# Strassen-Winograd MLP: weight sums to VectorE, their low parts to GpSimd, T sums two pairs ahead

## The diff under test

VectorE now forms the weight sums S1 to S4 (`add_s`) and GpSimd their low parts (`low_s`); before it was the other way round. The T sums of the next block are formed in pairs 5 and 6 of the block before it (T1 and T3, then T2 and T4), in tiles `t_full` that have a place of their own, over the expert weights `wqk_raw`, whose load waits for the last T split. The second layers of pairs 0 and 1 both run before the first Strassen pair. ScalarE rounds the second-layer weights right after the high part of a hidden tile. GpSimd's `join` calls stand in pairs 2 to 4.

```diff
--- before.py
+++ after.py
@@ -856,6 +856,7 @@
         return [w1_raw[:, 2 * k + f, 2 * d:2 * d + 2, :] for f in range(2) for d in range(2)]
 
     def sync_program(sp):
+        sp.wait_ge(t_split, 3 * MLP_BLKS)
         load_expert_weights(sp)
 
     def tensor_program(pe):
@@ -892,12 +893,8 @@
             product(banks[1][:, left], g, A12, "B21")
             pe.wait_ge(t1_split, n + 1)
             product(banks[1][:, right], g, S1, T1).then_inc(five_ready, 1)
-            if g == DIRECT:
-                pe.wait_ge(hidden_done, 2 * DIRECT - 1)
             product(banks[2][:, left], g, S4, "B22").then_inc(three_ready, 1)
             pe.wait_ge(t_split, 3 * n + 3)
-            if g == DIRECT:
-                pe.wait_ge(hidden_done, 2 * DIRECT)
             product(banks[3][:, left], g, S3, T3)
             product(banks[3][:, right], g, A22, T4).then_inc(first_done, 1)
 
@@ -929,11 +926,12 @@
         direct(1, 1, right).then_inc(right_half_done, 1)
         direct(1, 0, left).then_inc(direct_done, 1)
         direct(1, 1, left).then_inc(first_done, 1)
-        for f in range(2):
-            second(0, f)
+        for g in range(DIRECT):
+            for f in range(2):
+                second(g, f)
         for g in range(DIRECT, LASTG + 1):
             first(g)
-            if g % PAIRS > 0:
+            if g > DIRECT and g % PAIRS > 0:
                 for f in range(2):
                     second(g - 1, f)
             if g % PAIRS == PAIRS - 1:
@@ -991,6 +989,7 @@
                 return
             act.wait_ge((c12_done, c2_done)[f], nth(g))
             nc.scalar.activation(hid_h[f][:], c_full[f][:], ACT.Relu).then_inc(high_done, 1)
+            round_second(2 * g + f)
             act.wait_ge(high_done, 2 * nth(g - 1) + f + 1)
             nc.scalar.activation(c_full[f][:], c_full[f][:], ACT.Relu).then_inc(relu_done, 1)
 
@@ -998,6 +997,8 @@
             if of == T1:
                 act.wait_ge(t1_added, n + 1)
             else:
+                if n > 0:
+                    act.wait_ge(first_done, PAIRS * n)
                 act.wait_ge(t_added, 3 * n + (2, 2, 3)[of - 1])
             nc.scalar.activation(moving(n, of)[0], combined(n, of), ACT.Copy
                                  ).then_inc(t1_rounded if of == T1 else t_rounded, 1)
@@ -1019,24 +1020,23 @@
         relu(1, 0)
         round_second(2)
         round_t(0, T1)
-        round_a(3)
         relu(1, 1)
         round_second(3)
+        round_a(3)
         round_s(3)
         copy_one(2)
         for g in range(DIRECT + 1, LASTG + 2):
             n, k = g // PAIRS, g % PAIRS
             begins = k == 0 and g <= LASTG
             if begins:
-                round_t(n, T2)
-                round_t(n, T3)
+                for of in (T2, T3, T4):
+                    round_t(n, of)
             relu(g - 1, 0)
-            round_second(2 * g - 2)
+            if not begins:
+                round_a(g + 1)
+            relu(g - 1, 1)
             if begins:
-                round_t(n, T4)
-            round_a(g + 1)
-            relu(g - 1, 1)
-            round_second(2 * g - 1)
+                round_a(g + 1)
             round_s(g + 1)
             if g <= LASTG:
                 copy_one(g)
@@ -1050,15 +1050,22 @@
                 nc.scalar.activation(wvg_h[:], wvg_raw[:], ACT.Copy).then_inc(wvg_rounded, 1)
 
     def vector_program(dve):
-        def low_s(g):
+        def add_s(g):
             if g > LASTG:
                 return
-            s = g % 2
-            low = w_l[s][:, S1:S4 + 1, :, :].rearrange("p a d n -> p (a d n)")
-            dve.wait_ge(s_rounded, nth(g))
-            nc.vector.tensor_tensor(low, s_full[s][:].rearrange("p a d n -> p (a d n)"),
-                                    w_h[s][:, S1:S4 + 1, :, :].rearrange("p a d n -> p (a d n)").bitcast(F32),
-                                    ALU.subtract).then_inc(s_split, 1)
+            a11, a12, a21, a22 = raw_parts(g % PAIRS)
+            to = {a: s_full[g % 2][:, a - S1, :, :] for a in (S1, S2, S3, S4)}
+            at = 4 * nth(g - 1)
+            if g >= 2:
+                dve.wait_ge(first_done, g - 1)
+            if g < PAIRS:
+                dve.wait_ge(w_in[g // 2], 16 * (DT + 1))
+            nc.vector.tensor_tensor(to[S1], a21, a22, ALU.add).then_inc(s_added, 1)
+            nc.vector.tensor_tensor(to[S3], a11, a21, ALU.subtract).then_inc(s_added, 1)
+            dve.wait_ge(s_added, at + 1)
+            nc.vector.tensor_tensor(to[S2], to[S1], a11, ALU.subtract).then_inc(s_added, 1)
+            dve.wait_ge(s_added, at + 3)
+            nc.vector.tensor_tensor(to[S4], a12, to[S2], ALU.subtract).then_inc(s_added, 1)
 
         def add_u2(g):
             dve.wait_ge(one_copied, nth(g))
@@ -1105,9 +1112,9 @@
                 dve.wait_ge(right_half_done, 1)
             if of == T2:
                 dve.wait_ge(t_added, 3 * n + 1)
+            if of == T3 and n > 0:
+                dve.wait_ge(t_split, 3 * n)
             if of == T4:
-                if n > 0:
-                    dve.wait_ge(first_done, PAIRS * n)
                 dve.wait_ge(t_added, 3 * n + 2)
             for d in range(2):
                 to = combined(n, of)[:, d, :]
@@ -1126,7 +1133,6 @@
             if of == T1:
                 dve.wait_ge(t1_rounded, n + 1)
             else:
-                dve.wait_ge(t_added, 3 * n + 3)
                 dve.wait_ge(t_rounded, 3 * n + of)
             nc.vector.tensor_tensor(low, combined(n, of), high.bitcast(F32), ALU.subtract
                                     ).then_inc(t1_split if of == T1 else t_split, 1)
@@ -1148,31 +1154,33 @@
 
         low_hidden(0, 0)
         low_hidden(0, 1)
-        for of in (T3, T2, T4):
+        add_s(2)
+        for of in (T3, T2, T4, T1):
             add_t(0, of)
-        low_s(2)
         low_t(0, T2)
-        add_t(0, T1)
         low_hidden(1, 0)
         low_t(0, T1)
+        add_s(3)
+        low_hidden(1, 1)
         low_t(0, T3)
         low_t(0, T4)
-        low_hidden(1, 1)
-        low_s(3)
         add_u2(2)
         first_row(2)
         second_row(2)
         for g in range(DIRECT + 1, LASTG + 2):
             n, k = g // PAIRS, g % PAIRS
             begins = k == 0 and g <= LASTG
+            if begins:
+                low_t(n, T2)
+                low_t(n, T3)
+            else:
+                add_s(g + 1)
             low_hidden(g - 1, 0)
             if begins:
-                add_t(n, T4)
+                low_t(n, T4)
             low_hidden(g - 1, 1)
             if begins:
-                for of in (T2, T3, T4):
-                    low_t(n, of)
-            low_s(g + 1)
+                add_s(g + 1)
             if k == 0:
                 add_y(n - 1)
             if g <= LASTG:
@@ -1187,11 +1195,11 @@
             if n + 1 < MLP_BLKS:
                 if k == PAIRS - 3:
                     add_t(n + 1, T1)
+                    add_t(n + 1, T3)
                 if k == PAIRS - 2:
+                    add_t(n + 1, T2)
+                    add_t(n + 1, T4)
                     low_t(n + 1, T1)
-                if k == PAIRS - 1:
-                    add_t(n + 1, T3)
-                    add_t(n + 1, T2)
         low_y(MLP_BLKS - 1)
         dve.wait_ge(y_split, DT * MLP_BLKS)
 
@@ -1211,22 +1219,15 @@
             nc.gpsimd.tensor_tensor(w_l[s][:, A22, :, :], raw_parts(k)[3], w_h[s][:, A22, :, :].bitcast(F32),
                                     ALU.subtract).then_inc(a_split, 1)
 
-        def add_s(g):
+        def low_s(g):
             if g > LASTG:
                 return
-            a11, a12, a21, a22 = raw_parts(g % PAIRS)
-            to = {a: s_full[g % 2][:, a - S1, :, :] for a in (S1, S2, S3, S4)}
-            at = 4 * nth(g - 1)
-            if g >= 2:
-                pool.wait_ge(first_done, g - 1)
-            if g < PAIRS:
-                pool.wait_ge(w_in[g // 2], 16 * (DT + 1))
-            nc.gpsimd.tensor_tensor(to[S1], a21, a22, ALU.add).then_inc(s_added, 1)
-            nc.gpsimd.tensor_tensor(to[S3], a11, a21, ALU.subtract).then_inc(s_added, 1)
-            pool.wait_ge(s_added, at + 1)
-            nc.gpsimd.tensor_tensor(to[S2], to[S1], a11, ALU.subtract).then_inc(s_added, 1)
-            pool.wait_ge(s_added, at + 3)
-            nc.gpsimd.tensor_tensor(to[S4], a12, to[S2], ALU.subtract).then_inc(s_added, 1)
+            s = g % 2
+            low = w_l[s][:, S1:S4 + 1, :, :].rearrange("p a d n -> p (a d n)")
+            pool.wait_ge(s_rounded, nth(g))
+            nc.gpsimd.tensor_tensor(low, s_full[s][:].rearrange("p a d n -> p (a d n)"),
+                                    w_h[s][:, S1:S4 + 1, :, :].rearrange("p a d n -> p (a d n)").bitcast(F32),
+                                    ALU.subtract).then_inc(s_split, 1)
 
         def low_second(tile):
             if tile < 1:
@@ -1251,17 +1252,21 @@
             if dt == DT // 2:
                 low_a(1)
             join(0, dt)
-        add_s(2)
         low_second(1)
         low_a(2)
```

(21 more changed lines are left out.)

## The computation

```python
def _moe_ref(x, U, V, w_ch1, w_ch2):
    xt = x.transpose(0, 2, 1)
    h = xt @ U @ V
    u = x + h.transpose(0, 2, 1)
    ch = np.maximum(u @ w_ch1, 0.0) @ w_ch2
    return u + ch
```

## Baseline

| | |
|---|---|
| time, median of 3 runs | 689.85 us (689.58 to 690.99) |
| the profiled execution: time, span | 690.59 us, 688.5 us |
| TensorE (PE) busy | 654.3 us, 95% |
| VectorE (DVE) busy | 501.3 us, 73% |
| ScalarE (ACT) busy | 435.1 us, 63% |
| GpSimd (POOL) busy | 365.1 us, 53% |
| GpSimd, low second-layer weights, L1235, 128x512 | 47 of 1.50 us |
| GpSimd, low A weights, L1204, 128x512 | 23 of 1.91 us |
| VectorE, low hidden parts, L1097, 128x512 | 44 of 1.00 us |

### Profiler output for the unedited kernel

One profiled execution on the slowest core, in us unless ns is written; L12 is line 12 of the kernel. 1 busy time (PEld: TensorE's weight loads), 2 busy tenths in 40 slices (PEclk: granted clock), 3 DMA queues, 4 the chain that ended last, 5 costly groups with the idle time before them and its releaser, 6 DMA issues. The chain is left out here.

```text
span 688.5 us, 12182 instructions
## 1 busy us (share of the span) xinstructions
PE 654.3 (95%) x4142; PEld 534.8 (78%) x4142; DVE 501.3 (73%) x1034; ACT 435.1 (63%) x885; POOL 365.1 (53%) x312
## 2 busy tenths in 40 slices
PE   6999999999999999999799999899999999999987
PEld 4677677777676578898688897689897978788866
DVE  6788887887787768647589667787854768885582
ACT  5877777777777764365455563566445567676574
POOL 6544454535451059999569999399951013332120
PEclk9999999999999999999899999899999999999999
DMA  4142212311122791000000000000000000000102
GB/s 152 66 126 85 62 65 72 108 61 65 62 73 63 221 292 23 1 1 1 0 1 1 2 1 1 0 2 1 1 1 30 2 1 1 1 2 31 62 0 92
DMA packets 26940, 31.58 MB, mean 46 GB/s; under 512 B 9664, under 2 KB 20880, under 8 KB 26896
## 3 DMA queue, kind: packets, MB, share of 16 engines
q1 hardware_dynamic: 26896, 31.01, 14.4%
HBM read 26.75 MB, written 3.15 MB: 43 GB/s over the span
## 5 line engine op out<-in xcount | busy, mean ns | idle before, releaser
L440 ACT ACTIVATE probs<-psS,scale_bias 128x768 f32<-128x768 f32 x96 | 95.3, 992 | 31.7 <-DVE scale_bias L528 31.6
L518 DVE TENSOR_REDUCE negmax<-psS 128x1 f32<-128x768 f32 x96 | 91.7, 955 | 11.4 <-PE psS L338 9.4
L915 PE MATMUL psS<-hid_h,w_h 128*128 128x512 f32 x192 | 78.2, 407 | 9.5 <-POOL w_l L1235 9.1
L1235 POOL TENSOR_TENSOR w_l<-w_raw,w_h 128x512 fp32r<-128x512 f32 x47 | 70.1, 1499 | 32.0 <-ACT w_h L976 31.8
L1097 DVE TENSOR_TENSOR hid_l<-c_full,hid_h 128x512 fp32r<-128x512 f32 x44 | 43.8, 1000 | 55.4 <-ACT c_full L995 55.2
L351 PEld LDWEIGHTS psT<-ident,probs 128*128 128x128 f32 x576 | 65.6, 140 | 23.3 <-issue 17.9
L351 PE MATMUL psT<-ident,probs 128*128 128x128 f32 x576 | 81.0, 276 | 2.2 <-ACT w_raw L449 1.2
L993 ACT ACTIVATE hid_h<-c_full 128x512 fp32r<-128x512 f32 x44 | 27.7, 630 | 81.7 <-PE psS L915 54.9
L915 PE MATMUL psS<-hid_l,w_h 128*128 128x512 f32 x192 | 77.2, 402 | 0.0
L915 PE MATMUL psS<-hid_h,w_l 128*128 128x512 f32 x192 | 76.9, 401 | 0.0
L337 PE MATMUL psS<-k_hh,q_lh 128*128 128x384 f32 x192 | 72.4, 377 | 3.0 <-ACT probs L440 1.6
(11 more groups left out here) (266 smaller groups left out, 2003.2 us busy)
## 6 DMA issues: line engine op xcount, KB each, us to landing
raw<-qk SPq DMA_DIRECT2D x15, 768.0 KB, 4.5
w_raw<-w SPq DMA_DIRECT2D x16, 256.0 KB, 5.5
w_raw<-w SPq DMA_DIRECT2D x4, 1024.0 KB, 8.0
raw_v<-v_n SPq DMA_DIRECT2D x16, 192.0 KB, 2.3
out<-wqk_raw SPq DMA_DIRECT2D x11, 256.0 KB, 2.0
raw<-qk SPq DMA_DIRECT2D x2, 384.0 KB, 3.4
q_hb<-bits SPq DMA_DIRECT2D x30, 18.0 KB
k_lb<-bits SPq DMA_DIRECT2D x30, 18.0 KB
```

What stands on the lines that cost most here:

```text
L440: nc.scalar.activation(probs[j % 3][:].rearrange("p (c n) -> p c n", c=2), psS[:, j % 2, :, 0:HALF], ACT.Exp, bias=scale_bias[:, p, j, 1:2 ...
L518: nc.vector.tensor_reduce(negmax[:, p, j:j + 1], psS[:, j % 2, :, 0:HALF], AXIS.XY, ALU.max, negate=True).then_inc(rowmax_ready, 1)
L915: last = nc.tensor.matmul(y[dt], w[f][:, dt, :], h[f][:], start=(begins and m == 0), stop=(ends and m == 2))
L1235: nc.gpsimd.tensor_tensor(w2_l[tile % 2][:].rearrange("p a b -> p (a b)"), w2_raw[:, tile % FT, :], w2_h[tile % 2][:].rearrange("p a b -> ...
```

## Expected

TensorE was taken to set the pace in the middle stage, with losses at the two block steps (about 15.5 us). Steps give back 6 us, the start loses 3: 690 - 6 + 3 = 687 us, range 677 to 698.

## On the chip

The edit hardly moved the run time (+0.4%).

The changed kernel took 692.42 us (median of 7 runs, 691.14 to 695.09) against 689.85 us before: a ratio of 1.004, 95% interval 1.0026 to 1.0055. It is slower, by about 2.6 us. The profiled execution after took 691.14 us with a span of 689.4 us, the one before 690.59 us with 688.5 us.

The account below looks back on a forecast made before the run.

Parts of the forecast that it names:

- the sign: Whole kernel: 687 us against 690 before, so faster; chances 0.50 faster, 0.12 within 0.2%, 0.38 slower.
- The start: Before the first Strassen pair: low hidden parts behind eight T sums, 2.9 us idle become about 6, losing 3 us.
- the strongest way to end slower: Sums take 0.95 us each, VectorE overloaded at both steps, start idles 9 us with lowered clock: about 698 us.
- The step that failed: At each step between token blocks, VectorE runs late: 3 to 4 us of waits left.
- the 6 us forecast: The two steps between token blocks cost about 15.5 us; with less clock lost they give back about 6 us.
- The kind of wait: At the steps, waits for low second-layer parts and ScalarE's for T sums were to give way to low hidden parts.
- ordinary pairs would lose nothing: Ordinary pairs hold: VectorE gains a net 1.1 to 2.1 us per pair, while TensorE takes about 10.6 us.
- The clock: At the two steps between blocks, granted clock 0.90 means 3.0 and 3.5 us of lost work.
- The price of the weight sums: VectorE, each of 22 pairs: four sums add 2.8 to 3.8 us, 1.67 us leaves, net 1.1 to 2.1 us.
- The forecast's estimate for a sum: One 128x256 weight sum on VectorE: 0.95 us by a row of that shape, maybe 0.7 by longer rows.
- The row of 0.95 us: Profile row before the change: the same 128x256 shape between SBUF operands took 0.95 us on VectorE.

## Afterwards

### Why the prediction was wrong

**The outcome.** 687 us was forecast, faster by 3 us; 692.42 us was measured, slower by 2.6. The time lies inside the range of 677 to 698 us, but the sign was wrong.

**The main cause.** The changed kernel loses its time in the first stage of the MLP, and the stages behind it give too little back. In the first stage VectorE forms the four weight sums of pair 3 ahead of the low hidden part of pair 1's second tile. They take 4.2 us because GpSimd is working at the same time (with GpSimd idle such a sum takes 0.41 us), and TensorE, which now runs pair 1's second layer first, waits 2.4 us behind them. With these sums alone moved behind that low part the kernel took 689.31 us, 0.9993 of the kernel before (0.9982 to 1.0004), and the first stage fell from 44.2 to 41.6 us. In the profiled executions the first stage lost 3.1 us and the rest of the MLP gave back 1.3.

**The start was sized rightly, in part by luck.** The forecast was about 6 us of idle time in place of 2.9, a loss of 3 us, because the low hidden parts come behind eight T sums and two sets of weight sums. Measured: waits of 1.7, 2.4 and 1.5 us, 5.5 in all, and a first stage of 44.2 us against 41.1, a loss of 3.1 us. But the wait of 1.7 us was for a low second-layer part of GpSimd, which the forecast didn't name; 3.8 us were for low hidden parts. The 9 us of idle time at the start that the forecast named as the strongest way to end slower didn't come.

**The step that failed: 3 to 4 us of waits were to be left at each step between token blocks; 5.6 and 5.8 us were.** So the steps didn't give back the 6 us forecast; with all other pairs behind the first stage they gave back 1.3 us (231.7 us before, 230.4 us after). The kind of wait was right. TensorE's waits for the low second-layer parts, 3.7 and 4.9 us at the two steps before, went, ScalarE's waiting for T sums fell from 18.9 to 2.2 us, and what is left is for low hidden parts. At the steps themselves it is 3.0 us (2.5 and 0.5) and 3.2 us, as forecast; the 2.5 us stand behind two T sums, 4.1 us of VectorE's time, and a low T part, as forecast too. The sum left out the two pairs behind each step, where TensorE waits another 1.4 and 1.1 us: there too the low hidden parts stand behind the weight sums, which in the first of the two pairs took 4.6 us. The forecast held that ordinary pairs would lose nothing. The clock was mis-sized as well: 6.5 us of lost work was reckoned from the granted clock over whole windows, waits and all. By the rows of the 48 second-layer matmuls at a step, which need 11.06 us at full speed, the loss beyond the waits was 2.7 us at each step before, and 1.9 and 0.3 us after. So the clock gave back 3.2 us, and the waits, 8.7 us before and 11.4 after, took 2.6 of it.

**Why the waits were longer.** The price of the weight sums was right in the mean: 3.59 us a pair for 1.67 us removed, a net of 1.9 us where 1.1 to 2.1 was forecast. Where they stand in VectorE's queue, and what GpSimd does meanwhile, was not priced. Four runs bear on it.

- With 1.8 us of GpSimd's work per pair left out and VectorE's program untouched, the weight sums fell from 0.90 to 0.66 us, the waits for low hidden parts from 15.7 to 2.5 us and those for GpSimd's second-layer parts from 1.7 to 0.4 us. The kernel took 674.49 us, with the clock at full speed throughout. GpSimd's load is thus the condition of nearly all waits, the ones behind the steps too; whether its shorter queue helps beyond the 1.3 us was not separated from the stretching.
- With the exchange of work undone and the new order kept, TensorE still waited 3.2 and 3.3 us at the two steps for the low hidden part of the block's last pair, although VectorE was busy for only 42.9 us of a window of 55 (53.4 with the exchange). So the longest wait, that of the second step, comes with the new order and not with the weight sums.
- With the low T parts moved from in front of that low hidden part to behind it, the wait of 3.2 us at the second step fell to 0.5; the next two grew from 1.4 and 1.1 to 2.0 and 3.0 us, and the kernel took 695.56 us.
- A low hidden part got dearer, from 1.00 to 1.30 us, two of them in a pair. That too goes with the new order: 1.23 us with the exchange undone, 0.89 us with the exchange alone.

That the waits behind a step come from the place of the weight sums is read from the trace; no run moved the sums in these pairs alone. With the sums behind the low hidden parts in every pair the kernel took 707.35 us; by its rows ScalarE waits for them and so holds back a copy that VectorE needs.

**The forecast's estimate for a sum, 0.7 to 0.95 us, had no mechanism.** In the trace one and the same sum takes 0.41 us when GpSimd is idle and up to 1.52 us when it isn't, because it ends 0.28 us after the GpSimd instruction that was running when it began. The row of 0.95 us that the forecast went by was such a stretched time: a T1 sum of that shape took 0.94 to 0.96 us all six times before, and 0.42 us for one of the blocks after. So the mean came out right without a reason. One instruction of 1024 columns became four of 256, each of which can wait for a whole GpSimd instruction; that their number and not their length raised the price is argued, no run compared the two.

**The parts don't add.** The exchange of work alone, put into the kernel before, took 698.76 us (ratio 1.0121); the new order alone, with the exchange undone, took 694.05 us (1.0068), with GpSimd late for the second-layer parts nine times; together they took 692.42 us. The forecast reckoned one sum for both and didn't ask whether each would hold by itself. Whether the exchange gains on top of the new order is not settled by these, since the intervals of 692.42 and 694.05 us overlap; with the sums of pair 3 moved behind it does (689.31 us, 0.9982 to 1.0004, against 1.0044 to 1.0092).

### What to carry to other kernels

When work moves between VectorE and GpSimd, count VectorE's instructions with two SBUF operands that will run beside GpSimd, and price each by the GpSimd instruction it may stand behind, not by its own columns alone. Look at the place of the moved work in the in-order queue stage by stage, and at who waits for it: ahead of the low hidden parts the weight sums were right in the steady pairs (behind, 707.35 us, with ScalarE's program as it was) and wrong at the start (behind for one pair, 689.31 us). A busy share near 100% on a helper engine is no proof that it holds the others back: VectorE was busy for 53.4 of 55 us in the kernel of 692.42 us, for 53.6 in the one of 689.31 us, where TensorE didn't wait in that window, and for 42.9 in the one of 694.05 us. Look for the instruction that the waiting one stands behind, and check the engine that a row names against the ends of its instructions: two waits of 1.4 us put down to GpSimd ended 0.1 us after a low hidden part of VectorE and 1.0 us after GpSimd. The largest lever here was the load of GpSimd (674.49 us with 1.8 us of it a pair gone).

### What the runs showed of the hardware that was not expected

- A VectorE instruction that waits for GpSimd is shown as busy, not idle: the sum of 128x256 stands in the rows with 0.41 to 1.52 us and no idle time before it, so that busy share hides the wait. The same shape with one operand from PSUM took 0.41 to 0.43 us in all 22 pairs.
- Who begins first decides: of 88 such sums the 7 that began ahead of a GpSimd instruction and met it took 0.41 or 0.42 us, while 50 of the 52 that began inside one ended 0.27 to 0.29 us after its end.
- The changed kernel's runs spread over 4 us (691.14 to 695.09) with a mean granted clock of 0.993 to 0.998, while the kernel with GpSimd relieved spread over 0.3 us (674.30 to 674.58) at a clock of 1.00. In the kernel before, the granted clock was 0.90 in the windows of 340 to 370 and 425 to 460 us, around its two longest waits, and 1.00 in the windows of ordinary pairs between and behind them.
- The same wait can cost the clock or not. Behind the wait of 3.24 us at the step to block 2 the granted clock was 1.00 from 434.5 to 438.5 us in the changed kernel, and 0.50 (the level of 1.2 GHz) from 430 to 434 us in the one with the sums of pair 3 moved; beyond the wait the row of 48 matmuls lost 0.3 and 2.8 us.
